# Reordering VectorE's finishing links in a second feed-forward network, and one pair's masks in the first

## What was changed

In step 3 of the first network the four masking operations of pair 11 stand between the second and the third link, and no longer at the head of step 4. In the second network `finish` is split: `begin_finish` (the first link) stands between the clamp and the square of the next step, `end_finish` (the other three) behind the square. At the entry, the last two casts of weights on ScalarE that stood ahead of the first exponential stand behind the first tile's cast, their two subtractions on GpSimd one step later, the copies of the finished first network ahead of the second inverse, and the first tile is finished before the second square. At the end the last square and the late lo parts move accordingly.

```diff
@@ GpSimd
-                if n == STEPS:
+                if n == STEPS + 1:
                     split_in(2 * C - 2)
                     split_out(2 * C - 4)
@@ ScalarE
             g_hi_part(STEPS - 1)
-            win_hi_part(2 * C - 2)
-            wout_hi_part(2 * C - 4)
             nc.scalar.preload_act_table_set("natural_log_exp_and_others")
...
                 if n < 2 * STEPS:
-                    act.wait_ge(clamped, m + 1)
-                    nc.scalar.activation(nn[:], nn[:], ACT.Exp).then_inc(e_ready, 1)
+                    exp_h(n)
                 if m > LAG2 and tile_ends(n, LAG2):
                     copy_finished(n - LAG2)
-                if m == 2:
-                    g_hi_part(n - 1)
+                if m == LAG1 - 1:
+                    copy_finished(STEPS - 1)
+                    g_hi_part(STEPS)
+                    win_hi_part(2 * C - 2)
+                    wout_hi_part(2 * C - 4)
                 if n < 2 * STEPS:
...
-                if m == LAG1 - 1:
-                    copy_finished(STEPS - 1)
-                if 0 < m <= STEPS and m != 2:
+                if 1 < m <= STEPS:
                     g_hi_part(n - 1)
@@ VectorE, first network
                 if n == 1:
                     x_lo_part(FIRST)
+                if n == 3:
+                    mask_scores(FIRST + 3)
                 link(nc.vector.scalar_tensor_tensor(out=r[:], in0=turns[:], scalar=-PI2_LO, in1=r[:],
                                                     op0=ALU.mult, op1=ALU.add))
...
-                if 2 < n < MIX and n % 2 == 0 and j + 1 < PAIRS:
+                if 4 < n < MIX and n % 2 == 0 and j + 1 < PAIRS:
                     mask_scores(j + 1)
@@ VectorE, second network
-            def finish(n):
-                nn, inv, t = tmp_b[n % 3], tmp_a[n % 2], g_raw[n % 2][:]
+            def begin_finish(n):
+
                 dve.wait_ge(inv_ready, n - STEPS + 1)
                 dve.wait_ge(g_lo_done, min(n - 1, LAST - 2))
                 if n == LAST:
                     dve.wait_ge(late_g_lo_done, 1)
-                link(nc.vector.scalar_tensor_tensor(out=t, in0=nn[:], scalar=2.0, in1=inv[:], op0=ALU.add, op1=ALU.mult))
+                nc.vector.scalar_tensor_tensor(out=g_raw[n % 2][:], in0=tmp_b[n % 3][:], scalar=2.0, in1=tmp_a[n % 2][:],
+                                               op0=ALU.add, op1=ALU.mult).then_inc(finish_begun, 1)
+
+            def end_finish(n):
+                nn, inv, t = tmp_b[n % 3], tmp_a[n % 2], g_raw[n % 2][:]
+                dve.wait_ge(finish_begun, n - STEPS + 1)
                 link(nc.vector.scalar_tensor_tensor(out=t, in0=t, scalar=2.0, in1=inv[:], op0=ALU.subtract, op1=ALU.mult))
-                if n >= LAST - 1:
+                if n == LAST:
                     g_lo_late(n - 1)
-                if n == LAST - 1:
-                    square(LAST)
                 link(nc.vector.tensor_tensor(t, nn[:], t, ALU.mult))
...
             clamp(STEPS + 1)
+            begin_finish(STEPS)
+            end_finish(STEPS)
             square(STEPS + 1)
-            finish(STEPS)
             clamp(STEPS + 2)
             x2_lo_part(NT - 1, range(4))
-            finish(STEPS + 1)
             for n in range(STEPS + 2, 2 * STEPS):
-                if n < LAST:
-                    square(n)
                 if n > STEPS + 2:
-                    finish(n - 1)
-                if n < LAST:
-                    clamp(n + 1)
-            finish(LAST)
+                    clamp(n)
+                begin_finish(n - 1)
+                square(n)
+                if n == LAST:
+                    g_lo_late(LAST - 2)
+                end_finish(n - 1)
+            begin_finish(LAST)
+            end_finish(LAST)
             g_lo_late(LAST)
```

More of the change, by code:

```diff
@@ L275, in attention_ffn @@
         e_ready = sem("e_ready")
+        finish_begun = sem("finish_begun")
         nn_ready = sem("nn_ready")
@@ L927, in _, with exp_h @@
             g_hi_part(STEPS - 1)
-            win_hi_part(2 * C - 2)
-            wout_hi_part(2 * C - 4)
             nc.scalar.preload_act_table_set("natural_log_exp_and_others")
+            def exp_h(n):
+                act.wait_ge(clamped, n - STEPS + 1)
+                nc.scalar.activation(tmp_b[n % 3][:], tmp_b[n % 3][:], ACT.Exp).then_inc(e_ready, 1)
             for n in range(STEPS, 2 * STEPS + LAG2):
```

## The program it belongs to

```python
# attention: a local window of |i - j| < 16, and one key (maximum) and one value (mean) per block of 32
a = softmax(concat([where(mask_l, scale * q @ k.T, -1e9), scale * q @ k_sum.T + log(32)]))
x = a @ concat([v, v_sum])              # then 1536 tokens x 512
# first network
h = x @ w_in;  x = (h * cos(h)) @ w_out
# second network
h = x @ w_in
sp = where(h > 20, h, log1p(exp(minimum(h, 20))))
out = (h * tanh(sp)) @ w_out
```

## The kernel as it stood

| what | value |
| --- | --- |
| time, median of 3 | 613.06 us |
| profiled execution: its own time, its span | 612.09 us, 610.4 us |
| TensorE busy | 596.9 us (98%) |
| VectorE busy | 470.6 us (77%) |
| ScalarE busy | 318.0 us (52%) |
| GpSimd busy | 253.9 us (42%) |
| granted TensorE clock by slices of 15.3 us, in tenths | 9999899999... (fifth slice 8, all others 9) |

### One profiled run, no edit

The page is one execution under the profiler, slowest core; times in us unless marked ns, Lnnn a source line. Parts: engine busy times, 40 slices in busy tenths (PEclk is TensorE's granted clock), DMA queues, the critical chain, the costliest instruction groups (busy, mean ns, idle before and its releaser), DMA issues.

```text
span 610.4 us, 9025 instructions
## 1 busy us (share of the span) xinstructions
PE 596.9 (98%) x3322; PEld 472.9 (77%) x3322; DVE 470.6 (77%) x843; ACT 318.0 (52%) x628; POOL 253.9 (42%) x236
## 2 busy tenths in 40 slices
PE   8898999999999999999999999999999999999997
PEld 6676777777777778888887687777788888888885
DVE  5878887878665665778888678888888888877776
ACT  5856666647466543434343655444554454544442
POOL 5757777773222222266776323432222222222210
PEclk9999899999999999999999999999999999999999
DMA  8999232111111000222232100000100000100001
GB/s 301 317 360 263 73 107 55 39 39 50 49 38 42 30 1 0 63 93 84 90 104 86 35 0 1 0 2 1 63 7 1 1 0 2 69 1 1 1 0 69
DMA packets 29035, 38.72 MB, mean 63 GB/s; under 512 B 10816, under 2 KB 15424, under 8 KB 28992
## 3 DMA queue, kind: packets, MB, share of 16 engines
q1 hardware_dynamic: 28992, 38.15, 20.0%
HBM read 34.21 MB, written 3.15 MB: 61 GB/s over the span
## 4 chain that ended last, share of the span: by engine, by line
PE 77%; issue 11%; POOL 6%; DVE 4%; ACT 1%; POOLq 0%; DVEq 0%
PE ps L705 35%; PE ps L665 12%; PE ps L667 11%; PE ps L666 11%; POOL g_lo L495 3%; PE ps L642 2%; PE ps L606 2%; PE ps L624 2%; POOL wout_lo L483 1%; PE ps L731 1%; DVE arg L1022 1%; POOL win_lo L469 1%; DVE probs L983 1%; DVE arg L1024 1%; DVE probs L994 0%
## 5 line engine op out<-in xcount | busy, mean ns | idle before, releaser
L665 PE MATMUL ps<-x_hi,win_hi 128*128 128x512 f32 x384 | 154.2, 402 | 0.0
L667 PE MATMUL ps<-x_hi,win_lo 128*128 128x512 f32 x384 | 150.7, 392 | 0.0
L666 PE MATMUL ps<-x_lo,win_hi 128*128 128x512 f32 x384 | 150.0, 391 | 0.0
L495 POOL TENSOR_TENSOR g_lo<-g_raw,g_hi 128x512 fp32r<-128x512 f32 x45 | 58.3, 1295 | 183.3 <-ACT g_hi L860 179.2
L491 POOL TENSOR_TENSOR g_lo<-arg,g_hi 128x512 fp32r<-128x512 f32 x48 | 72.8, 1517 | 94.3 <-ACT g_hi L857 94.1
L919 ACT ACTIVATE arg<-arg,bias_halfpi 128x512 f32<-128x512 f32 x48 | 34.8, 724 | 115.2 <-DVE arg L1024 114.9
L665 PEld LDWEIGHTS ps<-x_hi,win_hi 128*128 128x128 f32 x384 | 72.0, 188 | 18.6 <-issue 2.3
L667 PEld LDWEIGHTS ps<-x_hi,win_lo 128*128 128x128 f32 x384 | 72.1, 188 | 16.4
L666 PEld LDWEIGHTS ps<-x_lo,win_hi 128*128 128x128 f32 x384 | 72.2, 188 | 15.2
L1082 DVE SCALAR_TENSOR_TENSOR tmp_b<-tmp_b 128x512 f32<-128x512 f32 x48 | 50.5, 1052 | 37.7 <-ACT tmp_b L936 37.7
L705 PE MATMUL ps<-wout_hi,g_hi 128*128 128x512 f32 x188 | 75.7, 402 | 2.4 <-DVE x_lo L1005 1.3
(11 more groups left out here) (93 smaller groups left out, 971.7 us busy)
## 6 DMA issues: line engine op xcount, KB each, us to landing
win_raw<-w_in_dram SPq DMA_DIRECT2D x32, 256.0 KB, 2.9
wout_raw<-w_out_dram SPq DMA_DIRECT2D x32, 256.0 KB, 3.1
k_t<-k_dram SPq DMA_DIRECT2D x8, 400.0 KB, 8.5
v_rows<-v_dram SPq DMA_DIRECT2D x4, 768.0 KB, 8.2
keys_ring<-kw_dram SPq DMA_DIRECT2D x16, 192.0 KB, 2.8
v_ring<-vw_dram SPq DMA_DIRECT2D x16, 192.0 KB
out_dram<-result SPq DMA_DIRECT2D x12, 256.0 KB, 2.2
q_ring<-q_dram SPq DMA_DIRECT2D x16, 128.0 KB, 2.7
```

The costliest lines, as they stand in the source:

```text
L495: nc.gpsimd.tensor_tensor(g2_lo[n % 3][:], g_raw[n % 2][:], g2_hi[n % 3][:].bitcast(F32), ALU.subtract).then_inc(g_lo_done, 1)
L665: nc.tensor.matmul(dst, win_hi[c][:, k, :], x_hi[t][k][:], start=(k == 0), stop=False)
L666: nc.tensor.matmul(dst, win_hi[c][:, k, :], x_lo[t][k][:], start=False, stop=False)
L667: last = nc.tensor.matmul(dst, win_lo[c][:, k, :], x_hi[t][k][:], start=False, stop=(k == KD - 1))
```

## Timing with the edit

Run time went down by 0.66%.

The changed kernel took 608.73 us (median of 6 runs, 607.31 to 609.83) against 612.51 us for the kernel before in the same measurements (6 runs, 611.96 to 613.56): a ratio of 0.9934, 95% interval 0.992 to 0.9947. That is 3.8 us less. The profiled execution took 608.88 us, its span is 606.9 us.

A forecast was written before the change was run, and what follows sets the result against it. The prediction took TensorE to bound the kernel nearly everywhere. Its terms, 1.4 us from the first network's masks and 3.4 us from the second network, summed as 613.06 - 1.4 - 3.4 = 608.3 us, range 606.3 to 610.3.

The forecast's parts named there:

- pair 11's masks: First network, step 4: masks moved between step 3's links remove 3.65 us locally; about 1.4 us stays after new waits.
- The second network: From 341 to 420 us about 3.6 us is lost; filling VectorE's wait and an earlier entry bring 3.4 us back.
- about 5: Second network's loop: a VectorE step falls from 5.3 to 5.9 us to about 5, under TensorE's 5.55.
- the masks of pair 12: First network, two steps on: these masks are now late, a new wait of about 1.8 us at the next transposes.
- pair 10's transposed weights: First network, weighing of pair 10: a new TensorE wait of 0.3 us.
- the old wait: First network, step 4: TensorE waits 2.08 us for transposes needing pair 11's masks, counted as removed.
- slow products: First network, behind step 4's transposes: twelve products take 4.34 us instead of 2.77; 1.57 us counted as removed.
- its way to the other side: Slow clock returns at pair 12, first finishing link delays square and logarithm: 613 us; within 0.2% 0.05, slower 0.02.
- The tail: End of the kernel: it keeps its slack; no gain or loss was booked.

## Afterwards

### Why the prediction was right in its total and wrong in one of its two terms

The prediction was 608.3 us (606.3 to 610.3), made of 1.4 us from pair 11's masks and 3.4 us from the second network; the kernel took 608.73 us, 3.8 us less than the 612.51 us of the kernel before beside it. That the total came so near is luck in part: the second network gave more than its term and the masks nothing, and the two errors cancel. The main cause of the gain is the second network: with its reordering alone, and the masks left as they were, the kernel took 607.20 us against 611.98 us (ratio 0.9922, 0.9907 to 0.9937). Part of these 4.8 us is the clock, which fell in none of its four executions; against the 13 executions of the kernel before in which it did not fall either (611.44 us) the gain is 4.2 us. The masks alone took 612.66 us against the same 611.98 us (1.0009, 0.9994 to 1.0023).

**The second network, predicted 3.4 us, measured 4.2 to 4.8 us alone and 4.56 us by the trace.** The mechanism was right. In the kernel before VectorE idled 0.70 us or more in nearly every step between its clamp and ScalarE's exponential, its steps took up to 5.90 us beside TensorE's 5.55 us, and TensorE ran short from the entry (340 us) on. The first finishing link, which needs only the step before, fills that idle time: VectorE's steps fall from 5.35 to 4.94 us, and from 5.90 to 5.50 us where GpSimd splits weights as well. These are two clamps of such steps in the kernel before, then two in the changed one:

```profile
374.73 0.68 DVE L1077 TENSOR_SCALAR tmp_b<-ps 128x512 f32<-128x512 f32 x1
...
380.63 0.68 DVE L1077 TENSOR_SCALAR tmp_b<-ps 128x512 f32<-128x512 f32 x1
```

```profile
372.75 0.68 DVE L1082 TENSOR_SCALAR tmp_b<-ps 128x512 f32<-128x512 f32 x1
...
378.25 0.68 DVE L1082 TENSOR_SCALAR tmp_b<-ps 128x512 f32<-128x512 f32 x1
```

It is mainly the eight steps with a split that cost time in the loop: six of TensorE's steps there (58 to 63) took 5.88 to 5.90 us before and take 5.55 us now. The prediction had "about 5" us for all of VectorE's steps. In these eight it is 5.50 us, under TensorE's pace by 0.05 us only, so that the gain came with little to spare. With the new loop order alone, under the old entry, the kernel took 608.72 us against 611.98 us (0.995). With the new entry alone it took 610.98 us (0.9984). In the traces the parts give 3.02 us and 1.39 us, and both together 4.56 us. The entry wins 1.85 us at its place, where TensorE waited 1.3 us for the lo parts of the first network's last tile, but under the old loop order 0.48 us of that is lost again, because VectorE's own pace decides when the products can run.

The term was too small because the prediction counted TensorE's lost matmuls from 341 to 420 us only. From 420 to 440 us the kernel before ran 85 matmuls and the changed one 89. Those four, at 0.230 us, are 0.9 us: the last product of a tile waited there for GpSimd's lo part, with VectorE still behind.

**Pair 11's masks, predicted 1.4 us less, measured 0.7 us more with an interval that holds zero.** The prediction saw that the masks of pair 12 would be the late ones two steps on, and put that wait at 1.8 us and a wait for pair 10's transposed weights at 0.3 us; they are 2.08 us and 0.62 us. (It counted the old wait of 2.08 us and 1.57 us of slow products as saved, 3.65 us; less 1.8 and 0.3 that gives 1.55 us, and it booked 1.4.) The step that failed is that it booked the 1.57 us of slow products behind the old wait as saved for good. They follow a wait and not a pair: in the changed kernel the twelve products behind the new wait took 4.33 us, where twelve take 2.77 us at the full clock. Locally that is 3.65 us saved and 2.08 + 0.62 + 1.56 us spent, 0.6 us more than before; by the trace TensorE's steps 4 to 8 took 0.67 us more. The prediction had this case as its way to the other side, and it came for the masks, though not for the second network.

The changed kernel's timeline shows the order of things (TensorE's wait for pair 10's transposed weights in step 4; then VectorE's argument and key maximum of step 5, the first and the last mask of pair 12, TensorE's transposes in step 6 and two of the products behind):

```profile
62.24 0.69 PE L643 MATMUL ps<-probs_t,v_ring 120*64 120x64 f32 x16 [0.62 <-ACT probs_t L828]
...
71.11 1.41 DVE L1029 TENSOR_SCALAR arg<-arg 128x512 f32<-128x512 f32 x1
...
72.43 0.94 DVE L971 TENSOR_REDUCE ksum<-k_t 128x24 f32<-128x768 f32 x1
...
73.30 0.27 DVE L986 CUSTOM_DVE_ANT_0 probs<-ps,mask 128x120 f32<-128x120 f32 x1
...
73.90 0.27 DVE L986 CUSTOM_DVE_ANT_0 probs<-ps,mask 128x120 f32<-128x120 f32 x1
...
74.28 0.62 PE L625 MATMUL ps<-ident,probs 128*120 128x128 f32 x4 [2.08 <-issue]
...
75.70 0.63 PE L706 MATMUL ps<-g_hi,wout_lo 128*128 128x512 f32 x1
76.12 0.63 PE L706 MATMUL ps<-g_hi,wout_hi 128*128 128x512 f32 x1
```

The masks end at 74.18 us, the transposes start 0.10 us later. Behind them one matmul follows the other by 0.42 us, where at the full clock it is 0.23 us: the lower of the two levels, 1.2 GHz for 2.4.

The reason that the wait can't be moved away is that VectorE and ScalarE together need more time for steps 3 to 7 than TensorE does. From sine to sine two of their steps took 13.46 to 13.50 us in the kernel with the second network alone, where two of TensorE's took 13.08 us while it waited for nothing (steps 8 to 10). The moved masks do not shorten this, they lengthen it: a sine that has to wait for them comes later, and the two steps up to it are 13.75 to 13.77 us. With pair 12's masks moved as well, the wait of 2.08 us split into 0.61 us for pair 11's transposed weights and 1.22 us for pair 13's masks. With the second batch's key maxima left out, it fell to 1.30 us only, while VectorE's wait for a sine grew from 1.22 to 1.90 us: the maximum right ahead of the masks counts, and the earlier ones vanish in ScalarE's chain of table load, copy, exponentials, cast and table load. From step 4 to step 9 TensorE takes 35.4 to 35.7 us where no half clock falls, whether the masks stand as before (35.54, 35.63, 35.64 us in three kernels), two pairs are moved (35.73 us) or the maxima are left out (35.42 us).

**The tail, predicted to keep its slack, kept it:** from step 95 to the end it is 20.79 us before and 20.62 us after.

### What to carry to other kernels

Fill an engine's wait inside a loop with a link that belongs to the neighbouring step, and compare the loop's period with that of the engine it feeds: here 5.90 us against 5.55 us made TensorE's steps as long as VectorE's, and 5.50 us was just enough. An operation that is moved ahead of a wait pays only if the engines behind it have time to spare up to the next wait of that kind; count the same wait one period later, with everything that followed it, the half clock included. When two edits come as one change, time each alone: here one made the whole gain, and the other nothing that could be measured.

### What the runs showed of the hardware that was not expected

The half clock behind TensorE's wait of 2.0 to 2.1 us comes in some executions and not in others of the same kernel. The profiled executions, one of each kernel, show both levels: twelve products behind such a wait took 4.34, 4.33 and 4.18 us at a mean granted clock of 0.996 to 0.997, and 2.77 us in three kernels at 1.000, with the same wait ahead of them. Taking a mean clock of 0.997 or less as its mark, 34 of 72 executions of the kernels with that wait had it, and none of the 10 executions of the two kernels whose longest wait there is 1.2 to 1.3 us. The share differs between kernels, from none of 4 (the second network alone) to 18 of 34 (the kernel before). In the traces it costs 1.4 to 1.6 us on the twelve products. Beside the experiments the kernel before had medians of 611.44 us (13 executions at 0.999 or more) and 612.86 us (10 at 0.997 or less), 1.4 us apart; with the masks alone the two groups are 0.5 us apart and with the entry alone 0.7 us, so the mark is a rough one. The Trainium skill, TensorE: Matmul & The Clock Gate, section "What's actually happening", says that the clock gate watches activity on a clock of its own that does not restart with the kernel; the trace agrees so far as the same wait is followed by either level, and no run here shows the watching itself.

VectorE's square took 0.68 us on its own and 1.60 us where GpSimd's subtraction had started 0.57 us earlier. It ended 0.55 us after that subtraction, so it seems to have waited for it rather than to have run beside it at a lower rate. The same holds in both kernels for the squares that met such a subtraction: wherever they began in it, they ended 0.55 to 0.56 us behind it. The Trainium skill, SBUF — State Buffer, section "SBUF: two separate sides", says that the pair of ports which VectorE and GpSimd share goes to whichever starts first, for its whole instruction; the square reads its tile on both inputs, and these rows agree. That is why a VectorE step gained 0.40 us and not the 0.70 us of filled idle time: the link fits into the wait, but the square still meets GpSimd's subtraction, which now takes longer itself (1.62 us for 1.29), and so the square takes 1.60 us for 1.27.
